# Routing tokens in groups of 12, 4, 4 and 4 tiles instead of 6, 6, 4, 4 and 4

### Which function is being tuned?

```python
# attention: batch 4, heads 8, sequence 768, head size 48
f = 1 / (1 + exp(-f_logit))
for t in range(S):
    state = f[:, :, t, :, None] * state + einsum('bhd,bhe->bhde', k[:, :, t], v[:, :, t])
    y[:, :, t] = einsum('bhd,bhde->bhe', q[:, :, t], state)
x = y as (3072 tokens, 384)
# experts: w1 (8, 384, 1024), w2 (8, 1024, 384)
noisy = x @ w_gate + log1p(exp(x @ w_noise)) * noise
top2, top2_w = the two largest of noisy, softmax over them
out[token] = sum over its two experts e of top2_w * (relu(x @ w1[e]) @ w2[e])
# dense: w_in (384, 2048), w_out (2048, 384)
h = out @ w_in;  result = (h - tanh(h)) @ w_out
```

### What was edited?

Groups 0 and 1 of six tiles become one group of twelve, so there are four chains instead of five. The pieces of each chain before the last group's, and the paced scatters, are put at other tiles. The scratch tiles of a chain are sized for the largest group (`MOST`), and the rank results get more columns of their PSUM bank.

```diff
-GROUPS = (6, 6, 4, 4, 4)
+GROUPS = (12, 4, 4, 4)
+MOST = max(GROUPS)
...
-FIRST_AT = {7: (0,), 13: (1,), 17: (2,), 21: (3,)}
-SECOND_AT = {8: (0,), 14: (1,), 18: (2,), 21: (3,)}
-RANKS_AT = {10: (0,), 16: (1,), 19: (2,), 22: (3,)}
-PLACES_AT = {10: (0,), 16: (1,), 20: (2,), 22: (3,)}
-ROWS_AT = {11: (0,), 16: (1,), 20: (2,), 22: (3,)}
+FIRST_AT = {12: (0,), 16: (1,), 21: (2,)}
+SECOND_AT = {13: (0,), 17: (1,), 21: (2,)}
+RANKS_AT = {14: (0,), 18: (1,), 22: (2,)}
+PLACES_AT = {14: (0,), 18: (1,), 22: (2,)}
+ROWS_AT = {14: (0,), 18: (1,), 22: (2,)}
...
-EARLY = 2
-PACE = {(0, 0): 12, (0, 2): 13, (0, 4): 14, (1, 0): 17, (1, 2): 18, (1, 4): 19, (2, 0): 21, (2, 2): 22}
-assert GROUP_AT[-1] == NT and max(GROUPS) == CHUNKS
+EARLY = 1
+PACE = {(0, 2 * n): 14 + n for n in range(1, 6)}
+assert GROUP_AT[-1] == NT
...
-R_A, R_B, R_FLAG = D, D + E * CHUNKS, D + 2 * E * CHUNKS
+R_A, R_B, R_FLAG = PAIRS * HPAD, PAIRS * HPAD + E * MOST, PAIRS * HPAD + 2 * E * MOST
...
-        r = {n: sb("r_" + n, [P, E, CHUNKS], stack=early) for n in
+        r = {n: sb("r_" + n, [P, E, MOST], stack=early) for n in
...
-        v = {n: sb("v_" + n, [P, CHUNKS], stack=early) for n in
+        v = {n: sb("v_" + n, [P, MOST], stack=early) for n in
```

### Where does the old version spend its time?

One profiled execution on the slowest core, in us unless ns is written; L12 is line 12 of the kernel. 1 busy time (PEld: TensorE's weight loads), 2 busy tenths in 40 slices (PEclk: granted clock), 3 DMA queues, 4 the chain that ended last, 5 costly groups with the idle time before them and its releaser, 6 DMA issues.

```text
span 1033.6 us, 15278 instructions
## 1 busy us (share of the span) xinstructions
PE 1002.6 (97%) x6390; PEld 893.1 (86%) x6390; DVE 439.9 (43%) x905; ACT 335.3 (32%) x618; POOL 276.6 (27%) x162
## 2 busy tenths in 40 slices
PE   4999989899999999999999999999999999999998
PEld 4887778799999999999999998888888888888887
DVE  6899985222222232222323226534434344344332
ACT  6676542221222222221222224433333333333322
POOL 1004654816070613416070632301102011010000
PEclk8999989999999999999999999999999999999999
DMA  9998535424132331414142232201101011010000
GB/s 352 403 415 317 201 121 207 151 102 165 51 118 104 111 111 50 150 45 150 50 139 84 85 121 82 62 1 62 31 31 46 16 48 45 1 62 1 30 1 31
DMA packets 33482, 112.48 MB, mean 109 GB/s; under 512 B 4352, under 2 KB 17792, under 8 KB 28672
## 3 DMA queue, kind: packets, MB, share of 16 engines
q0 software_dynamic: 10032, 60.56, 16.6%
q1 hardware_dynamic: 23376, 50.88, 13.9%
HBM read 76.82 MB, written 34.60 MB: 108 GB/s over the span
## 4 chain that ended last, share of the span: by engine, by line
PE 90%; DVE 6%; issue 2%; ACT 1%; DMA 0%; SPq 0%; DVEq 0%; ACTq 0%
PE bank L1020 22%; PE bank L1045 19%; PE bank L1070 19%; PE bank L1082 19%; PE bank L1002 2%; PE bank L906 2%; PE bank L960 1%; DVE am L1257 1%; PE bank L1041 1%; PE bank L1040 1%; PE bank L915 1%; PE bank L893 1%; PE bank L935 1%; PE bank L944 1%; DVE ft L1213 1%
## 5 line engine op out<-in xcount | busy, mean ns | idle before, releaser
L1445 DVE SCALAR_TENSOR_TENSOR g_lo<-bank,g_hi 128x384 fp32r<-128x384 f32 x128 | 71.3, 557 | 326.2 <-ACT g_hi L693 326.1
L1045 PE MATMUL bank<-slots,g_hi 128*128 128x384 f32 x768 | 196.3, 336 | 0.0
L1082 PE MATMUL bank<-g_hi,slots 128*128 128x512 f32 x576 | 192.8, 389 | 0.0
L693 ACT ACTIVATE g_hi<-bank 128x384 fp32r<-128x384 f32 (+1 forms) x128 | 66.4, 519 | 362.2 <-PE bank L1041 189.9
L1020 PE MATMUL bank<-dx_hi,slots 128*128 128x448 f32 (+1 forms) x768 | 173.2, 361 | 2.3 <-DVE dx_lo L1437 1.2
L1070 PE MATMUL bank<-dx_hi,slots 128*128 128x512 f32 x576 | 148.5, 393 | 0.6 <-DVE dx_lo L1626 0.6
L1020 PEld LDWEIGHTS bank<-dx_hi,slots 128*128 128x128 f32 x768 | 137.6, 190 | 9.0 <-DVE dx_lo L1437 1.4
L1045 PEld LDWEIGHTS bank<-slots,g_hi 128*128 128x128 f32 x768 | 139.5, 188 | 2.6 <-DVE d_out L1609 0.2
L1045 PE MATMUL bank<-slots,g_lo 128*128 128x384 f32 x384 | 128.9, 336 | 0.0
L1082 PEld LDWEIGHTS bank<-g_hi,slots 128*128 128x128 f32 x576 | 108.1, 188 | 22.5
L1070 PEld LDWEIGHTS bank<-dx_hi,slots 128*128 128x128 f32 x576 | 106.5, 188 | 22.1 <-issue 0.9
(11 more groups left out here) (140 smaller groups left out, 1110.3 us busy)
## 6 DMA issues: line engine op xcount, KB each, us to landing
raw_w<-w_all POOLq DMA_DIRECT2D x20, 1536.0 KB, 6.7
qk<-qk_t SPq DMA_DIRECT2D x11, 1024.0 KB, 9.4
expert_rows<-raw_w POOLq DMA_DIRECT2D x6, 1536.0 KB, 10.5
xg<-expert_rows SPq DMA_DIRECT2D x16, 576.0 KB, 4.2
expert_outs<-d_out SPq DMA_DIRECT2D x48, 192.0 KB, 2.0
vt<-v_pad SPq DMA_DIRECT2D x12, 512.0 KB, 10.2
ft<-f_t SPq DMA_DIRECT2D x11, 512.0 KB, 7.7
out<-d_out SPq DMA_DIRECT2D x18, 256.0 KB, 2.2
```

Of the source, the lines that this page charges most:

```text
L693: nc.scalar.activation(g_hi[:, s % 2, 0:n], pDH[s % 2][:, 0:n], ACT.Relu).then_inc(m_hhi, 1)
L1045: done = mm(pD[j][:, 0:D], g_part[:, s % 2, first:first + P], w_part, start=c == 0 and q == 0, stop=c == FK - 1 and q == 2)
L1082: done = mm(pD[j][:, :], slots[:, at:at + P], g_part[:, s % 2, :], start=c == 0 and n == 0, stop=c == FC - 1 and n == 2)
L1445: done = vec.scalar_tensor_tensor(g_lo[:, s % 2, 0:whole], pDH[s % 2][:, 0:whole], 0.0, g_hi[:, s % 2, 0:whole].bitcast(F32), ALU.max, ALU ...
```

### How fast was the old version?

| what | before |
|---|---|
| median of 3 runs | 1036.76 us |
| the profiled execution's own time | 1035.3 us |
| its span in the trace | 1033.6 us |
| granted TensorE clock, mean | 0.985 of full |
| TensorE (PE) busy | 1002.6 us, 97% |
| VectorE (DVE) busy | 439.9 us, 43% |
| ScalarE (ACT) busy | 335.3 us, 32% |
| GpSimd (POOL) busy | 276.6 us, 27% |
| chain that ended last, by engine | PE 90%, DVE 6%, issue 2%, ACT 1% |

### What was predicted before the run?

VectorE was taken to set the pace in attention where chains run, TensorE elsewhere at 4.77 us a tile. A gain of 5.9 us and a loss of 4 summed to 2 us less, 1034.8 us, range 1029.5 to 1039.5.

### What happened to the run time?

Run time stayed within half a per cent, up by 0.49%.

The kernel became slower: 1041.36 us median of 20 runs (1038.33 to 1044.79) against 1036.36 us of 20 runs before (1034.37 to 1039.05). The ratio is 1.0049, 95% interval 1.0040 to 1.0059, so 5.0 us. The profiled execution after has a span of 1039.7 us and a granted TensorE clock of 0.987 in the mean.

A forecast was written before the change was run, and what follows sets the result against it.

The forecast's parts named there:

- the sum by stretches: Attention from tile 7 on: gain 5.9 us, loss 4, then even, then unchanged; together 2 us less.
- the outcome given 0.71: Whole kernel: time within 0.5% of before, chance 0.71; faster by over 0.5% had 0.20, slower 0.09.
- The chain of twelve costs about 10.5 us: VectorE in attention: 0.27 us per instruction at 96 elements, 10.5 us per chain; VectorE does some 6.5 us less.
- Tiles 7 to 11 fall to TensorE's 4.77 us each, a gain of 5.9: Attention tiles 7 to 11 lose their chain and take 23.9 us instead of 29.8, limited by TensorE.
- Tiles 12 to 16 take about 34.5 us: Attention: they hold the whole chain of twelve and the next chain's first piece, 34.5 instead of 30.6 us, a loss of 4.
- Tiles 17 to 20 come out even: Attention tiles 17 to 20: they trade a chain's pieces, with no net change in time.
- From tile 21 on the schedule is as before: End of attention and expert stages: schedule as before from tile 21, expert stages untouched.
- Nothing on TensorE waits for the scatters: GpSimd's scatters end somewhat earlier, and no TensorE work waits for them.
- The strongest way to slower: Full DMA queues cut the gain at tiles 7 to 11 to 1 us; stall at tile 14 lowers TensorE's clock: 1040 us.

### Why was the prediction wrong?

The prediction was 1034.8 us, 2 us faster, with a range up to 1039.5; the kernel became 5.0 us slower, 1041.36 us. **The main cause is the placing of the routing work.** A routing chain is some 36 small dependent VectorE instructions, cut into pieces that stand behind VectorE's work for chosen tiles of 128 tokens. A chain over twelve tiles cannot begin before the scores of tile 11 are there, and with its pieces at tiles 12, 13 and 14 the saved VectorE work turns into idle time. VectorE is busy for 4.3 us less from tile 7 to the first expert product, and idle for 7.7 us more.

With the pieces one tile later and spread over one tile more, and with 12 of GpSimd's 32 scatters in front of the experts' first load left out, the kernel took 1034.56 us; with the same scatters left out and the pieces where the change puts them, it took 1041.21 us. These 6.7 us (0.9990 against 1.0054 of the kernel before) are the placing alone, with the same groups and the same chains. In the profiled executions of the two, 5.4 us of it stand in tiles 7 to 22 and 3.4 us up to the first expert product; where the rest of the difference of the medians arises is not shown. With all scatters the spread pieces took 1049.01 us, so no kernel with the group of twelve and all its scatters was faster than before.

What failed is the sum by stretches. It forecast 2 us less; up to the first expert product the profile shows 3.3 us more. Three of its four stretches were off the same way, by 1.8 us (tiles 7 to 11), 2.2 us (12 to 16) and 2.3 us (from 21 on, which it left untouched). That the time is still within 0.5% of before, the outcome given 0.71, is no merit of this sum.

- **The chain of twelve costs about 10.5 us: right.** Its pieces take 2.8, 2.4, 0.4, 2.2 and 3.0 us in the VectorE timeline after, 10.8 together without the wait for ScalarE, and its instructions take 0.26 us at 96 elements where 0.27 was estimated. By the same count the first chain of six before took 9.0 us where 8.5 was said, so the pieces shrink by 7.2 us and not 6.5. VectorE's busy time, which leaves out the gaps between these instructions, fell by 4.3 us. The Trainium skill says on its page "Perfetto Trace Analysis", section "Optimizing Scalar/DVE Operations", that grouping into larger operations can improve throughput if the engine is saturated. The trace agrees for the instructions, 0.26 us at 96 elements against 0.21 at 48; it bought no time, since VectorE did not stay saturated.
- **Tiles 7 to 11 fall to TensorE's 4.77 us each, a gain of 5.9: wrong by 1.8.** They took 25.66 us for five, not 23.9, a gain of 4.1. The step that failed was to take one distance of 4.77 us, between the same transpose in two consecutive tiles before, for every tile: it was read across the last of the six tiles of a sequence, in which TensorE has no product of keys and values to make (0.62 us elsewhere). Three of the five tiles take 5.3 to 5.4 us.
- **Tiles 12 to 16 take about 34.5 us: wrong by 2.2.** They took 36.70. The sum counted VectorE's work (32.52 us busy, and the small gaps of a dependent chain) and left no room for waits. The chains wait 0.85 and 0.69 us for ScalarE's logarithm, because the first piece now stands in the tile in which the last scores arrive; and in the 10 us of tile 14, which holds the last piece of the chain as well, TensorE waited 3.7 us for VectorE. After that the granted clock was 0.50 in tile 15 (0.66 from 100 to 110 us), and VectorE waited 0.95 us for TensorE before tile 16.
- **Tiles 17 to 20 come out even: nearly.** They took 22.18 us, 0.9 less.
- **From tile 21 on the schedule is as before: the schedule is, the time is not.** Tiles 21 and 22 took 8.46 and 9.05 us instead of 7.59 and 7.68. Before, some 3 us of VectorE work in tile 20 covered ScalarE's first copy of the weights (2.65 us); the change takes that work away, and the copies at tiles 20 and 21 stand in the chain of work that ended last. TensorE's wait behind the second copy is the same in both kernels, 1.9 us; before, VectorE was later still. This is shown from both sides: in the kernel before, moving that VectorE work from tile 20 to 19 lengthened tiles 21 and 22 by 2.3 us and the kernel by 3.1; in the kernel after with part of the scatters left out, moving the copies to tiles 14 and 18 shortened the two tiles by 1.9 us and the kernel by 2.1 (1.0025 against 1.0054 of before, with intervals that just overlap). TensorE's clock may have a share in this that was not separated: in the profile of that last run the granted clock in tile 22 was 1.00, and 0.62 without the move; but it was 0.50 before the change too, where the tile took 7.68 us.
- **Nothing on TensorE waits for the scatters: right, but with hardly any room.** The first expert load was issued at 152.36 us and took up to 3.9 us for each of its two parts, and TensorE read its rows from 157.54 us on. With 12 of the 32 scatters before the first expert load left out, the load was issued 13 us earlier and the time stayed, 1041.21 against 1041.36 us. The prediction also had the scatters end earlier; they end later, since the rows of twelve tiles come at 102 us. With all scatters, everything that shortened the attention was taken back by the wait for that load: the spread pieces alone took 1049.01 us with a wait of 13 us, the earlier weight copies alone 1043.40 us (4 runs) with one of 5.4 us.
- **The strongest way to slower named full DMA queues in tiles 7 to 11: wrong.** The DMA share there is 1.02, yet TensorE is busy for all 25.66 us of the stretch. The slower end came from the other part of that sentence, the loss at tiles 12 to 16 and a lower clock after the stall at tile 14, and from tiles 21 and 22, which it did not name. That its 1040 us lies near the measured time is in part luck.

In the two profiled executions, before and after, the attention accounts for 3.5 us, the start of the first expert product going from 159.82 to 163.32 us. Another 1.5 us appear in 18 products of the second expert part after a common wait at about 200 us, over which the granted clock was 0.50 where it was 0.70 before; the last product ends 5.2 us later, and the other 0.9 us between the two profiled executions lie behind it. These products took between 4.67 and 6.13 us in the eight profiles, and 6.13 also in the kernel that takes 1034.56 us, so they do not follow the change. How much the clock adds to the difference of the medians stays open.

### What carries over to other kernels?

Work saved on an engine counts only in the stretch where that engine sets the pace: before fewer and larger steps are forecast, write for each stretch what the work falls to there and where it now has to stand, since a larger batch starts later. Work that looks like load on the pacing engine may be covering another engine's long instruction; look at what comes to light when it moves away. And when something is right with no room to spare (here the scatters in front of a load), treat it as the next limit: two of these runs, with the pieces spread and with the weight copies moved, gained time in the attention and lost more of it there.

### What was not expected of the hardware?

A scatter of 128 rows by an indirect DMA occupies GpSimd for 0.97 us with 0.3 us of issue before the next, and every few of them one takes between 1.4 and 2.9 us. The 32 of the kernel after ran from 102.3 to 151 us, about 1.5 us each, with hardly a pause: a rate that has to be planned for like an engine's. The start is also less steady than was thought: VectorE's first instruction for tile 7 began between 51.9 and 55.0 us in the eight profiles, though the eight kernels do the same work up to there.
